# Layer 1, tile 0: where the scalar and vector engines put the previous pair's split, and when weight pieces get their low parts

### What does this kernel compute?

```python
qn = q / (norm(q, axis=1) + 1e-6); kn = k / (norm(k, axis=1) + 1e-6)
s = kn.transpose(0, 2, 1) @ qn / tau          # 256 x 256
a = softmax(s, -1)
x = (v @ a).reshape(6016, 256)
h = x @ w_in1                                 # 6016 x 2048
x = where(h > 0, h, exp(min(h, 0)) - 1) @ w_out1      # layer 1
h = x @ w_in2
out = (h * sigmoid(h)) @ w_out2               # layer 2
```

### What does the change do?

In tile 0, and in slots 0 and 2 of tile 1 ("lead" slots), ACT takes the first relu of the pair before the previous pair's high part, not after it, and DVE takes the previous pair's low part before this pair's g. In tile 0 DVE also does the slot's side work (turning v, form sums, form low parts, low parts of v) before g, not at the slot's end. The low part of a weight piece, so far done in the slot after that of its high part, comes in the same slot, directly behind g.

```diff
+SLOTS_LEAD = 0, 2
 # ACT, slot_one
+                lead = ph.tile == 0 or ph.tile == 1 and k in SLOTS_LEAD
+                if lead:
+                    relu(ph, k, 0)
                 if is_wino:
                     one_plain_hi(*back)
                 elif back:
                     normal_hi(*back)
-                relu(ph, k, 0)
+                if not lead:
+                    relu(ph, k, 0)
                 exp(ph, k, 0)
                 relu(ph, k, 1)
                 exp(ph, k, 1)
...
 # DVE, slot_one
+                lead = ph.tile == 0 or ph.tile == 1 and k in SLOTS_LEAD
+                if lead and back:
+                    normal_lo(*back)
+                if ph.tile == 0 and k == SLOT_ZERO_V_TURN:
+                    v_transpose(*ph.v_next[:2])
+                for n in range(4):
+                    if ph.tile == 0 and k == SLOTS_ONE_FORMS_SUM[n]:
+                        one_forms_sum(n)
+                for c in range(CB):
+                    if ph.tile == 0 and k == SLOTS_ZERO_V_LO[c]:
+                        vT_lo(*ph.v_next, c)
+                if ph.tile == 0 and k in SLOTS_ONE_FORMS_LO:
+                    one_forms_lo(SLOTS_ONE_FORMS_LO.index(k))
                 one_g(ph, k)
                 if back and back[1] in back[0].wino:
                     one_sums_lo(*back)
-                elif back:
+                elif back and not lead:
                     normal_lo(*back)
...
-                if back and weights_in_slot(*back) is not None:
-                    weights_lo(dve, weights_in_slot(*back))
+                if weights_in_slot(ph, k) is not None:
+                    weights_lo(dve, weights_in_slot(ph, k))
...
-                if ph.tile == 0 and k == SLOT_ZERO_V_TURN:
-                    v_transpose(*ph.v_next[:2])
-                (and the three other side jobs, moved up as they are)
```

### What does the profiler show before the change?

One profiled execution on the slowest core, in us unless ns is written; L12 is line 12 of the kernel. 1 busy time (PEld: TensorE's weight loads), 2 busy tenths in 40 slices (PEclk: granted clock), 3 DMA queues, 4 the chain that ended last, 5 costly groups with the idle time before them and its releaser, 6 DMA issues.

```text
span 1006.2 us, 14653 instructions
## 1 busy us (share of the span) xinstructions
PE 996.6 (99%) x5256; PEld 899.1 (89%) x5256; DVE 851.6 (85%) x1046; ACT 740.6 (74%) x1125; POOL 10.2 (1%) x11
## 2 busy tenths in 40 slices
PE   9989999999999999999999999999999999999998
PEld 8878899999998999999999888888888888888997
DVE  7768899999999999998886777887878887888886
ACT  6778888888888888888887666666666666666664
POOL 0300000000000000000000000000000000000000
PEclk9999999999999999999999999999999999999999
DMA  9912212303123123030003423335236235234333
GB/s 350 375 18 62 54 48 42 82 21 77 50 41 90 48 43 80 20 106 18 4 20 126 155 88 137 111 81 186 80 95 200 76 94 170 106 94 130 111 99 89
DMA packets 137404, 97.54 MB, mean 97 GB/s; under 512 B 114176, under 2 KB 120832, under 8 KB 137344
## 3 DMA queue, kind: packets, MB, share of 16 engines
q1 hardware_dynamic: 136736, 96.26, 31.9%
q10 hardware_dynamic: 608, 0.49, 0.2%
HBM read 77.07 MB, written 19.66 MB: 96 GB/s over the span
## 4 chain that ended last, share of the span: by engine, by line
PE 94%; ACT 2%; DVE 2%; issue 1%; DMA 1%; DVEq 0%; ACTq 0%
PE banks L1358 47%; PE banks L1563 21%; PE banks L1501 13%; PE banks L1473 9%; PE banks L1368 4%; ACT g_raw L770 1%; ACT g_raw L775 1%; DVE g_parts L1049 0%; DMA weight_stage<-w_in 0%; DMA early_qk<-k 0%; PE banks L1597 0%; DVE g_raw L1044 0%; PE banks L1470 0%; DVE w_in_parts L434 0%; ACT g_parts L785 0%
## 5 line engine op out<-in xcount | busy, mean ns | idle before, releaser
L1358 PE MATMUL banks<-x_parts,w_in_parts 128*128 128x512 f32 (+1 forms) x1152 | 274.9, 375 | 0.0
L1358 PE MATMUL banks<-xT_parts,a_w_in 128*128 128x512 f32 (+1 forms) x1152 | 259.4, 375 | 0.1
L1358 PEld LDWEIGHTS banks<-x_parts,w_in_parts 128*128 128x128 f32 x1152 | 215.6, 189 | 28.5 <-ACT g_pair L882 1.0
L1563 PE MATMUL banks<-g_pair_parts,w_forms 128*128 128x512 f32 (+1 forms) x987 | 239.3, 375 | 0.0
L1358 PEld LDWEIGHTS banks<-xT_parts,a_w_in 128*128 128x128 f32 x1152 | 213.6, 189 | 23.9 <-issue 0.5
L1563 PEld LDWEIGHTS banks<-g_pair_parts,w_forms 128*128 128x128 f32 x987 | 186.5, 189 | 22.1
L882 ACT ACTIVATE g_pair<-banks 128x512 f32<-128x512 f32 (+1 forms) x192 | 112.9, 588 | 126.7 <-PE banks L1358 119.6
L1044 DVE SCALAR_TENSOR_TENSOR g_raw<-g_raw,banks 128x1024 f32<-128x1024 f32 (+1 forms) x96 | 115.0, 1197 | 36.3 <-ACT g_raw L775 34.4
L1243 DVE TENSOR_TENSOR g_pair_parts<-g_forms,g_pair_parts 128x1024 fp32r<-128x1024 f32 (+1 forms) x96 | 115.1, 1200 | 21.8 <-ACT g_pair_parts L891 21.6
L891 ACT ACTIVATE g_pair_parts<-g_forms 128x1024 fp32r<-128x1024 f32 (+1 forms) x96 | 99.4, 1036 | 33.9 <-PE banks L1563 33.2
L775 ACT ACTIVATE g_raw<-g_raw 128x512 f32<-128x512 f32 (+1 forms) x192 | 119.6, 623 | 6.1
(11 more groups left out here) (112 smaller groups left out, 864.9 us busy)
## 6 DMA issues: line engine op xcount, KB each, us to landing
w_forms<-w_forms SPq DMA_DIRECT2D x48, 896.0 KB, 4.6
w_forms<-w_out_forms SPq DMA_DIRECT2D x8, 896.0 KB, 4.2
early_qk<-q SPq DMA_DIRECT2D x23, 256.0 KB, 7.6
early_qk<-k SPq DMA_DIRECT2D x22, 256.0 KB, 7.9
y_raw<-y_sums SPq DMA_DIRECT2D x40, 128.0 KB, 2.1
x_parts<-y_raw SPq DMA_DIRECT2D x10, 512.0 KB, 5.5
out<-out_tile SPq DMA_DIRECT2D x40, 128.0 KB, 2.7
v_in<-v SPq DMA_DIRECT2D x36, 128.0 KB, 3.4
```

The source lines that it names most:

```text
L1358: mm = pe.matmul(dst, lhsT, rhs, start=first and n == 0, stop=last and n == len(todo) - 1)
L1563: mm = pe.matmul(m_banks[m][:, 0:u.n], ring[k % N_RING][:, form, x, :], by_turns(gp2[k % 2][:, y, operand, 0:u.n]), start=k == 0 and part ...
```

### How long did it take before?

| | before |
|---|---|
| time of the profiled execution | 1007.96 us, span 1006.2 us |
| busy PE / DVE / ACT | 996.6 / 851.6 / 740.6 us |
| PE's idle time before L1473 (`normal_down`), whole kernel | 3.6 us in 3 waits on DVE g_parts L1049, longest 2.9 |
| granted clock 68 to 70 / 70 to 72 / 72 to 74 us | 0.82 / 0.50 / 0.83 |
| granted clock of the other stretches looked at between 60 and 120 us | 1.00 |
| ACT, idle for DMA weight_stage<-w_in | 2.26 us before 96.00, 1.15 us before 101.45 |
| ACT in tile 0, each: w parts L428 / form parts L830 / v turned L697 (two) | 1.04 / 1.26 / 1.14 us |
| DVE in tile 0, each: weight low part L434 / form low part L1145 | 1.22 / 1.49 us |

### Faster or slower?

Faster: a run takes 0.66% less time than it did.

The changed kernel took 1001.94 us (median of 4, 1001.54 to 1002.03) beside 1008.52 us for the kernel before (median of 4, 1007.59 to 1009.65): a ratio of 0.9934, 95% interval 0.9916 to 0.9951. The profiled execution took 1002.03 us with a span of 1000.2.

The account below looks back on a forecast made before the run. PE was taken to bound the kernel almost everywhere (996.6 of 1006.2 us busy). From 1008.85 us, less 5.3 for waits and clock, plus 0.3 for small new waits, it forecast 1003.8 us, range 1002.8 to 1005.8.

Parts of the forecast that it names:

- allowance of 0.3 us for new waits: On PE, running about 5 us ahead with near-zero margins: 0.3 us added to the forecast time for small new waits.
- The first wait and the clock: Before tile 0's first multiplication down: PE waits 2.91 us, then 12 matmuls at granted clock 0.50 take 1.77 us more.
- The first wait is a matter of order alone.: Pair 0's low part, ready at 64.88, starts on DVE only at 68.34, behind pair 1's g; reordering removes the 2.91 us.
- The 0.37 and 0.28 us waits have the same form.: PE's waits for g's low part, 0.28 us before pair 6's multiplication down and 0.37 in tile 1, should go too.
- The prediction's sentence on the staged loads: Early weight low parts also release the two staged loads that ACT waited for; no size given.
- The sum: PE's three waits (2.91, 0.28, 0.37 us) and 1.77 us of clock make 5.3 us, all on the path.
- The clock term: Behind the first wait, 12 matmuls take 4.36 us against 2.59 at full clock: 1.77 us more.
- The base: The whole kernel's time before the change, 1008.85 us, from which the gain was subtracted.
- The contrary way: Loop from g back to g, lengthened by DVE side work: 1.1 us over PE's 5.18 in seven slots, 1011.2 us; slower: 0.02.
- Margins "near zero": ACT's slots 4 and 5, 5.4 to 5.6 us against PE's 5.18, leave pairs 5 and 6 just in time.

### Why was the prediction right in direction and wrong in size?

The main cause of the gain is that PE no longer waits for pair 0's low part in tile 0 and so keeps its clock: 3.08 us of wait and 1.61 us of half clock, of 6.15 us in the stretch from layer 1's first product up to the fifth of tile 1. With the older order put back in that one slot, wait and half clock came back and the kernel took 1007.2 us, 5.3 more than the changed kernel. But this gain needs the second part of the change. The kernel before took 1008.8 us; with the new order alone, and the weight pieces' low parts late as before, it took 1005.8; with the low parts moved forward alone 1007.0; with both 1001.9 to 1002.2. So the two bring 3.0 and 1.8 us apart and 6.6 to 6.7 together. With the new order in the one slot alone the kernel took 1007.5 us, and with that slot and the early low parts 1004.0.

The prediction was right on this cause and wrong on the size. The step that failed is its sum, which priced PE's waits by their idle rows: the two small waits stood in it at 0.65 us and cost 1.46, and the first at 2.91 and cost 3.08. An allowance of 0.3 us for new waits, and a base that was 0.3 us too high, made the miss of 1.9 us larger in the same direction.

**The first wait and the clock.** The prediction said that the low part would start at about 64.9 and end at 66.1, before PE's need at 66.7. It starts at 65.08 and ends at 66.30, the wait is gone, and the clock stays full. Right. That the idle stretch lowers the clock was tested apart: with the older order and 12 extra matmuls in the wait, the granted clock was 1.00 there and the product behind took 2.69 us, not 4.20. The page "TensorE: Matmul & The Clock Gate" of the Trainium skill (section "What's actually happening") says that an idle array has half of its clock, 1.2 in place of 2.4 GHz, and that only these two levels occur. The trace agrees, with 0.50 in the 2 us that lie whole in the fall, 1.00 outside it, and values between where it begins or ends within the 2 us.

**"The first wait is a matter of order alone."** True of the wait, which went with the order of one slot. Not true of the gain, which the prediction booked as all on the path, with 0.3 us for whatever PE would meet when it ran 5 us ahead. The rest of the change decides what it meets, and two limits stood ready. One is the weight chain: a staged piece's low part on DVE frees the place for the next load but one, which lands about 4.1 us later (low part done at 91.91, ACT released at 96.00), and ACT takes its high part in a fixed place of its queue. Before, the first staged low part was at 90.69 and ACT stood 2.26 us for the load; now it is at 83.58 and ACT does not stand. With the new order in that one slot alone, ACT stood 2.02 and 2.73 us, and PE 0.86 and 1.58 before the last two products down. With the low parts put back late in the changed kernel, ACT stood 2.27 and 1.26 us and the time was 1005.8. The other is the passage from the new order to the older one, which puts the next low part behind two relus, two exps and a g: PE waited 1.80 us when it came after slot 1 of tile 0, 1.23 after slot 2, 1.16 at the end of tile 0. In the changed kernel it comes at a slot of tile 1 whose pair has the form with parts in two steps, where it costs nothing. That is what the new order is for in slots 3 to 7, and in tile 1: with the early low parts and only slots 1 and 2 in the new order, the kernel took 1003.7 us.

**"The 0.37 and 0.28 us waits have the same form."** Not shown, and for tile 0 against the runs: with the weight low parts moved alone, and the order untouched, all small waits vanished, 1.36 us of the stretch and 1.8 us of the time. With the new order and late low parts, one of 0.34 us before pair 6's product down was there still; that of tile 1 was not, but it stood behind two other new waits there (0.50 and 0.23 us), so which part of the change removes it stays open. The prediction's sentence on the staged loads named the right mechanism and gave it no price.

**The sum, where the number went wrong.** It took 2.91 + 0.28 + 0.37 us of idle rows and 1.77 of clock, 5.3. The stretch gained 6.15. An idle row counts from the modelled end of the last matmul to the next start, and the stretch around it loses more: from start to start the first wait was 3.08, and the small ones 1.46 where rows showed 0.65, one of them with no row at all. A wait cost about 0.16 us more in front, the tail of the last matmul that otherwise overlaps the next (12 matmuls are 2.75 us busy and 2.59 apart), and, where the clock stayed full, about 0.1 behind (2.86 in place of 2.75). The page "TensorE: Matmul & The Clock Gate" of the Trainium skill (section "Single matmul latency") gives a constant of about 0.166 us that a single matmul takes beside its columns. The trace's 0.16 agrees, but it rests on ends that the profile models, so it is no measurement of its own; the distances between starts are. The clock term was too large by the same tail, as I held a busy time of 4.36 against a distance of 2.59. The net is 0.82 us. A further 0.3 us was added for small new waits, of which this stretch has none and the rest of tile 1 has one of 0.15 us.

**The base.** I took terms of one profiled execution (1007.96 us) from a median of 1008.85 that a fourth run brought to 1008.52. In a second profile of the kernel before, the stretch was 0.39 us longer, with a longer half clock and longer waits of pairs 6 and 7; that is 6.54 us above the changed kernel's, near the 6.6 to 6.7 us of the medians. The two profiles of the changed kernel agree to 0.01 us. That the length of the fall differs from one execution to the next fits (4.20, 4.39, 4.17 and 4.30 us for the same 12 matmuls in four profiles), and so do the spreads of eleven executions: 2.1 to 2.9 us for three kernels with the fall, 1.0 and 1.3 for two without it. Against it stands the kernel with the new order in one slot alone, which had no fall and spread over 2.4 us. The start of layer 1, which lay between 58.11 and 59.33 us in the profiles, goes into every time as well. So of the miss of 1.9 us, 0.8 is the price of waits and clock in the sum, 0.3 the allowance, 0.3 the base, and the last 0.4 is what the medians lie further apart than the first two profiles. How much of that the fall makes is argued, not shown.

**The contrary way.** That side work in front of g could cost the gain was sound, as a matter of amount and not of place. One more operation of 1.14 us in each of seven slots made the changed kernel 7.0 us slower, 1009.2; moving the side work back behind g changed the stretch by 0.02 us. Margins "near zero" was close: of 8.0 us of added work about 1.0 us was hidden.

### What carries over to other kernels?

Price a wait by the distance from start to start of the groups around it, not by its idle row, and look at that distance also where no idle is shown. When a wait of several us goes, ask which chain was only just fast enough behind it; here a two-place weight buffer whose release stood one slot late held back about 2 of the new order's 5 us, and the order in the one slot that mattered most brought only 1.2 us by itself. Where two orders of a pipeline meet, put the seam where the next consumer has slack.

### What did the runs show of the hardware?

In this stretch the clock fell only after the longest wait: after 2.91 us idle in each of the four profiles that had it, and not after 1.80, 1.23 or 1.16 us, nor with six waits of up to 0.86 us one after another. After the fall the product of 12 matmuls took 4.17 to 4.39 us against 2.59. With the wait filled and nothing else changed, the product behind it was 1.5 us faster but the stretch only 0.8 us shorter, for the weight chain then held PE back 0.75 us longer at pair 6; with that chain shortened, the filling gave back its whole 1.6 us. A wait of PE cost 0.16 us in front of it and about 0.1 us behind it over its idle row, and a gap without any idle row cost 0.15 to 0.4 us.
